# Moving w_1's low halves from VectorE to GpSimd and re-ordering the beginning of a fused attention, gate and MLP kernel

## What was changed

The low halves of all pieces but 2 and 3 are now made on GpSimd; for a piece of w_1 ScalarE writes raw times g back over the raw piece after it has rounded it (`gain_done`), and GpSimd subtracts. Before, VectorE did that product and subtraction in one instruction. In the beginning unit 0's reciprocal sums come before unit 1's maxima, transposes 1 and 2 come together, the scores of unit 3 come before the products with w_val, and the whole attention of unit 3 and the scores of unit 4 come before the first `up`. Unit 3's scores go into the banks of acc, and y goes to SBUF ahead of the moments for two of three sub-tiles. The tables of the first tile become like those of the other tiles, and w_1's pieces are spread over its steps one at a time.

```diff
@@ -39,7 +39,7 @@
 RING = 4
 STAGE = RING + SUB
-LO_ON_DVE = {2, 3, *range(2 * KB, PIECES)}
+LO_ON_DVE = {2, 3}
@@ -50,33 +50,33 @@
 def pv_at(t):
     b = SUB * (t + 1)
-    return {1: 3, 3: 4, 6: 5, 11: 6} if t == 0 else {0: b + 1, 3: b + 2, 10: b + 3}
+    return {2: b + 1, 5: b + 2, 10: b + 3} if t == 0 else {0: b + 1, 3: b + 2, 10: b + 3}
 def qk_at(t):
     b = SUB * (t + 1)
-    return {0: 4, 3: 5, 6: 6, 11: 7} if t == 0 else {0: b + 2, 3: b + 3, 10: b + 4}
+    return {2: b + 2, 5: b + 3, 10: b + 4} if t == 0 else {0: b + 2, 3: b + 3, 10: b + 4}
 def inverses_at(t):
     b = SUB * (t + 1)
-    return {1: 4, 4: 5, 7: 6, 12: 7} if t == 0 else {1: b + 2, 4: b + 3, 11: b + 4}
+    return {0: b + 1, 3: b + 2, 6: b + 3, 11: b + 4} if t == 0 else {1: b + 2, 4: b + 3, 11: b + 4}
 def transposes_at(t):
     b = SUB * (t + 1)
     both = (0, 1)
-    return {1: (4, both), 4: (5, both), 10: (6, both), 13: (7, (0,)), 14: (7, (1,))} if t == 0 else {
-        1: (b + 2, both), 8: (b + 3, (0,)), 9: (b + 3, (1,)), 13: (b + 4, (0,)), 14: (b + 4, (1,))}
+    first = {1: (b + 1, both), 4: (b + 2, both)} if t == 0 else {1: (b + 2, both)}
+    return first | {8: (b + 3, (0,)), 9: (b + 3, (1,)), 13: (b + 4, (0,)), 14: (b + 4, (1,))}
 def conv_at(t):
-    return {6 + j: j for j in range(KB)} if t == 0 else {4 + j: j for j in range(KB)}
+    return {(5 if t == 0 else 4) + j: j for j in range(KB)}
 def taps_at(t):
-    return 6 if t == 0 else 3
+    return 5 if t == 0 else 3
 def sigmoid_at(t):
@@ -84,11 +84,11 @@
 def val_at(t):
-    return {7 + j: j for j in range(KB)} if t == 0 else {6 + j: j for j in range(KB)}
+    return {6 + j: j for j in range(KB)}
 def project_at(t):
-    return {12 + s: s for s in range(SUB)} if t == 0 else {11 + s: s for s in range(SUB)}
+    return {11 + s: s for s in range(SUB)}
 def norm_at(t):
@@ -96,7 +96,7 @@
-W1_AT = {0: 2, 2: 2, 3: 2, 5: 2, 8: 1, 9: 1, 10: 1, 11: 1}
+W1_AT = {0: 2, 1: 1, 2: 1, 4: 1, 5: 1, 6: 1, 7: 1, 8: 1, 9: 1, 10: 1, 11: 1}
 assert EARLY + sum(W1_AT.values()) == PIECES
...
@@ -370,15 +364,15 @@
             sp.dma_start(g_ln[:], g_t).then_inc(gain_here, 16)
             load_piece(2)
             load_piece(3)
+            load_qk(3)
             load_v(2)
             for n in range(KB, 2 * KB):
                 load_piece(n)
-            load_qk(3)
             for n in range(2 * KB, EARLY - 1):
                 load_piece(n)
             load_v(3)
+            load_piece(EARLY - 1)
             load_qk(4)
-            load_piece(EARLY - 1)
             load_v(4)
             load_w2_raw(2)
             load_w2_raw(3)
@@ -387,6 +381,8 @@
             load_w2_raw(0)
             load_w2_raw(1)
             load_qk(5)
+            load_v(5)
+            load_qk(6)
             w1_next = EARLY + SUB
             for t in range(NT):
                 for s in range(NB):
...
@@ -441,6 +438,8 @@
                 pe.wait_ge(norm_done, U + 1)
                 if U == 0:
                     pe.wait_ge(ident_here, 16)
+                if U == SUB:
+                    pe.wait_ge(gate_done, KB)
                 for i in range(HH):
                     cols = slice(i * P, (i + 1) * P)
                     last = pe.transpose(first_t_bank(U)[:, cols],
...
@@ -538,10 +540,13 @@
             def transpose_xn(n, s):
                 pe.wait_ge(xn_done, SUB * n + s + 1)
                 if n == 0:
-                    if s != 1:
+
+                    if s == 0:
                         pe.wait_ge(gate_done, KB)
+                    elif s == 1:
+                        pe.wait_ge(first_t_done, FIRST)
                     else:
-                        pe.wait_ge(h_done, KB)
+                        pe.wait_ge(yout_done, 1)
                 elif s == 0:
                     pe.wait_ge(yout_done, SUB * (n + 1))
                 elif s == 1:
...
@@ -588,18 +593,24 @@
             qk(0)
             qk(1)
             qk(2)
-            for U in range(SUB):
-                transpose_first(U)
-                pv_first(U)
+            transpose_first(0)
+            pv_first(0)
+            transpose_first(1)
+            transpose_first(2)
+            pv_first(1)
+            pv_first(2)
+            qk(3)
             val_first()
-            for s in range(SUB):
-                project_part(s, 0)
-            for s in range(SUB):
-                project_part(s, 1)
-            qk(3)
+            for k in range(2):
+                for s in range(SUB):
+                    project_part(s, k)
             for s in range(SUB):
                 project_part(s, 2)
                 project_part(s, 3)
+                if s == 1:
+                    transpose_first(3)
+            pv_first(3)
+            qk(4)
             for s in range(SUB):
                 transpose_xn(0, s)
             for t in range(NT):
...
@@ -621,8 +631,6 @@
                                 transpose_xn(n, sub)
                     if s > 0:
                         down(t, s - 1)
-                    if t == 0 and s == 0:
-                        transpose_first(3)
                 down(t, NB - 1)
         @block.scalar
@@ -636,6 +644,7 @@
                     act.activation(hi, raw[stage_of(n)], ACT.Copy).then_inc(w_hi_done, 1)
                 else:
                     act.activation(hi, raw[stage_of(n)], ACT.Copy, scale=g_ln[:, k:k + 1]).then_inc(w_hi_done, 1)
+                    act.activation(raw[stage_of(n)], raw[stage_of(n)], ACT.Copy, scale=g_ln[:, k:k + 1]).then_inc(gain_done, 1)
             def split_w2_hi(J):
                 act.wait_ge(w2_raw_in[J % RING], 16 * (J // RING + 1))
@@ -694,11 +703,12 @@
                 if s == 0:
                     wait(act, y_out[n % 2], 16 * SUB * (n // 2))
                     if n == 0:
-
                         act.wait_ge(pv_done, SUB)
-                        act.wait_ge(xn_done, SUB)
                     if n == 1:
                         lo_wait(act, PIECES - 1)
+                if n == 0 and s == SUB - 1:
+
+                    act.wait_ge(xn_done, SUB)
                 act.activation(y[n % 2][:, s, :], y_bank(n, s), ACT.Copy).then_inc(yout_done, 1)
             def round_xt(n, s):
@@ -714,41 +724,46 @@
             exps(0)
             exps(1)
+            first_t_to_sbuf(0)
+            exps(2)
             split_hi(0)
-            exps(2)
-            first_t_to_sbuf(0)
             split_hi(1)
-            round_x(0)
             split_hi(2)
             first_t_to_sbuf(1)
+            round_x(0)
+            first_t_to_sbuf(2)
             split_hi(3)
-            first_t_to_sbuf(2)
+            split_hi(4)
+            split_hi(5)
             round_x(1)
             round_x(2)
             first_tap(0, 0)
             first_tap(0, 1)
-            split_hi(4)
-            split_hi(5)
+            exps(3)
+            split_hi(6)
             gate_sigmoid(0, 0)
             first_tap(0, 2)
-            split_hi(6)
+            split_hi(7)
             gate_sigmoid(0, 1)
             round_h(0, 0)
             first_tap(0, 3)
-            split_hi(7)
+            split_hi(8)
             gate_sigmoid(0, 2)
             round_h(0, 1)
-            split_hi(8)
+            split_hi(9)
             gate_sigmoid(0, 3)
             round_h(0, 2)
+            split_hi(10)
             round_h(0, 3)
-            for n in range(9, EARLY):
-                split_hi(n)
-            exps(3)
+            split_hi(11)
+            first_t_to_sbuf(3)
+            y_to_sbuf(0, 0)
+            y_to_sbuf(0, 1)
             for s in range(SUB):
                 round_xt(0, s)
-            for s in range(SUB):
-                y_to_sbuf(0, s)
+            y_to_sbuf(0, SUB - 1)
+            round_x(3)
+            exps(4)
             w1_next = EARLY
             for t in range(NT):
                 n = t + 1
...
@@ -785,15 +798,9 @@
             dve.memset(minus_half[:], -0.5).then_inc(init_done, 1)
             def split_lo(n):
-                _, k, hi, lo = piece(n)
-                if n == 2 * KB:
-                    dve.wait_ge(gain_here, 16)
+                _, _, hi, lo = piece(n)
                 dve.wait_ge(w_hi_done, n + 1)
-                if n < 2 * KB:
-                    dve.tensor_tensor(lo, raw[stage_of(n)], hi.bitcast(F32), ALU.subtract).then_inc(dve_lo_done, 1)
-                else:
-                    dve.scalar_tensor_tensor(lo, raw[stage_of(n)], g_ln[:, k:k + 1], hi.bitcast(F32), ALU.mult,
-                                             ALU.subtract).then_inc(dve_lo_done, 1)
+                dve.tensor_tensor(lo, raw[stage_of(n)], hi.bitcast(F32), ALU.subtract).then_inc(dve_lo_done, 1)
             def maxes(U):
                 if U >= UNITS:
...
@@ -893,7 +895,7 @@
             def moments(n, s):
                 at = SUB * n + s
-                dve.wait_ge(y_done if n == 0 else yout_done, at + 1)
+                dve.wait_ge(y_done if at == SUB - 1 else yout_done, at + 1)
                 dve.bn_stats(stats[:, s, :], y_source(n, s)).then_inc(bn_done, 1)
```

(95 more changed lines are left out.)

## The program it belongs to

```python
# attention, for each chunk of 32 queries
scores = scale * np.matmul(q_c, k_full.transpose(0, 1, 3, 2))
scores = scores - np.max(scores, axis=-1, keepdims=True)
a = np.exp(scores)
a = a / (np.sum(a, axis=-1, keepdims=True) + 1e-09)
out[:, :, c_start:c_end] = np.matmul(a, v_full)
# x = heads side by side, [4, 768, 512]
for k in range(5):
    gate_pre += conv_w[k][None, None, :] * xp[:, k:k + S, :]
gate = 1.0 / (1.0 + np.exp(-gate_pre))
x = (gate * (x @ w_val)) @ w_out
mu = np.mean(x, axis=-1, keepdims=True)
var = np.mean((x - mu) ** 2, axis=-1, keepdims=True)
xn = (x - mu) / np.sqrt(var + 1e-06) * g_ln
out = x + np.maximum(xn @ w_ch1, 0.0) @ w_ch2      # w_ch1 512x2048, w_ch2 2048x512
```

## Baseline

| | |
|---|---|
| time, median of 3 | 768.91 us |
| the profiled execution's own time | 770.67 us |
| its span | 768.9 us |
| TensorE busy | 743.4 us (97%) |
| VectorE busy | 397.4 us (52%) |
| ScalarE busy | 210.8 us (27%) |
| GpSimd busy | 134.0 us (17%) |

### Its profile

The page is one execution under the profiler, slowest core; times in us unless marked ns, Lnnn a source line. Parts: engine busy times, 40 slices in busy tenths (PEclk is TensorE's granted clock), DMA queues, the critical chain, the costliest instruction groups (busy, mean ns, idle before and its releaser), DMA issues.

```text
span 768.9 us, 14056 instructions
## 1 busy us (share of the span) xinstructions
PE 743.4 (97%) x5904; PEld 665.1 (87%) x5904; DVE 397.4 (52%) x796; ACT 210.8 (27%) x380; POOL 134.0 (17%) x130
## 2 busy tenths in 40 slices
PE   3879999999999999999999999999999999999998
PEld 3859887789988899888988889888998899889897
DVE  4777875566435564366544664356643655123112
ACT  3554533223121323123221232212322223111110
POOL 3424433211110111101120111201111011110000
PEclk9999999999999999999999999999999999999999
DMA  9536954375243442345324552426523433225341
GB/s 326 172 104 200 342 162 161 110 234 165 83 138 115 174 157 89 112 151 196 107 82 151 177 180 83 137 90 200 165 83 103 136 103 105 83 83 165 123 136 69
DMA packets 37870, 110.56 MB, mean 144 GB/s; under 512 B 4528, under 2 KB 4656, under 8 KB 37808
## 3 DMA queue, kind: packets, MB, share of 16 engines
q1 hardware_dynamic: 37808, 109.67, 43.4%
HBM read 94.97 MB, written 14.68 MB: 143 GB/s over the span
## 4 chain that ended last, share of the span: by engine, by line
PE 90%; DVE 6%; issue 1%; ACT 1%; DMA 1%; SPq 0%; POOL 0%; ACTq 0%; DVEq 0%; POOLq 0%
PE acc L418 12%; PE z L418 12%; PE z L420 11%; PE z L419 11%; PE acc L420 11%; PE acc L419 11%; PE m L420 5%; PE m L418 5%; PE m L419 5%; PE m L478 3%; PE scores L434 2%; DVE w_lo L795 1%; DVE gate_xn L885 1%; DMA k<-in_k_t 1%; PE scores L551 1%
## 5 line engine op out<-in xcount | busy, mean ns | idle before, releaser
L919 DVE SCALAR_TENSOR_TENSOR hid_lo<-z,hid_hi 128x384 fp32r<-128x384 f32 x128 | 71.3, 557 | 273.1 <-ACT hid_hi L713 272.8
L418 PE MATMUL z<-xt_hi,w_hi 128*128 128x384 f32 x512 | 173.8, 340 | 2.5 <-DVE xt_lo L914 2.1
L420 PE MATMUL z<-xt_hi,w_lo 128*128 128x384 f32 x512 | 172.7, 337 | 0.0
L419 PE MATMUL z<-xt_lo,w_hi 128*128 128x384 f32 x512 | 172.5, 337 | 0.0
L713 ACT ACTIVATE hid_hi<-z 128x384 fp32r<-128x384 f32 x128 | 62.8, 491 | 358.4 <-PE z L420 358.3
L418 PE MATMUL acc<-w,hid_hi 128*128 128x512 f32 x384 | 154.4, 402 | 0.0
L420 PE MATMUL acc<-w,hid_lo 128*128 128x512 f32 x384 | 152.2, 396 | 0.0
L419 PE MATMUL acc<-w,hid_hi 128*128 128x512 f32 x384 | 151.9, 396 | 0.0
L418 PEld LDWEIGHTS z<-xt_hi,w_hi 128*128 128x128 f32 x512 | 96.4, 188 | 9.2 <-DVE xt_lo L914 2.4
L419 PEld LDWEIGHTS z<-xt_lo,w_hi 128*128 128x128 f32 x512 | 96.4, 188 | 5.3
L420 PEld LDWEIGHTS z<-xt_hi,w_lo 128*128 128x128 f32 x512 | 96.5, 189 | 0.0
(11 more groups left out here) (126 smaller groups left out, 805.2 us busy)
## 6 DMA issues: line engine op xcount, KB each, us to landing
w<-w_kept SPq DMA_DIRECT2D x112, 512.0 KB, 3.3
k<-in_k_t SPq DMA_DIRECT2D x23, 384.0 KB, 5.7
w_kept<-w SPq DMA_DIRECT2D x16, 512.0 KB, 5.2
v<-in_v_w SPq DMA_DIRECT2D x20, 384.0 KB, 5.0
out_y<-y SPq DMA_DIRECT2D x24, 256.0 KB, 4.4
q<-in_q_t SPq DMA_DIRECT2D x23, 256.0 KB, 5.1
stage<-in_w SPq DMA_DIRECT2D x18, 256.0 KB, 4.4
y<-in_w SPq DMA_DIRECT2D x14, 256.0 KB, 4.1
```

The source lines that it names most:

```text
L418: pe.matmul(dst, sh, mh, start=first, stop=False)
L419: pe.matmul(dst, sh, ml, start=False, stop=False)
L420: return pe.matmul(dst, sl, mh, start=False, stop=last)
L919: dve.scalar_tensor_tensor(hid_lo[j % 2][:], z[:, j % 2, 0:TILE], 0.0, hid_hi[j % 2][:].bitcast(F32), ALU.max, ALU.subtract).then_inc(hidl ...
```

## On the chip

The edit saved 0.77% of the run time.

The changed kernel takes 762.59 us (median of 5 runs, 761.9 to 763.92) beside 768.91 us (5 runs, 766.28 to 770.32): ratio 0.9923, 95% interval 0.9901 to 0.9945. The profiled execution has a span of 762.1 us. First part 1 of its page: busy us, share of the span and instructions.

A forecast was written before the change was run, and what follows sets the result against it. The prediction took TensorE as the bound, busy nearly everywhere, with gains only in its holes in the first 150 us. It summed 3 + 3.9 + 1 - 1.5 = 6.4 us saved, giving 762.5 us, range 759.0 to 766.0.

The forecast's parts named there:

- The fourth unit's work as a gift of 3.9 us: Beginning: unit 4's scores (1.12 us), unit 3's transposes (0.82) and product with v (1.99) move into idle time: 3.9 us.
- The first up-projection 3 us earlier: Beginning: the first up-projection starts about 3 us earlier than 53.05 us, near 50.
- the exchange of the first sums and the second maxima: Beginning, VectorE: unit 0's reciprocal sums before unit 1's maxima; with transposes and rounding, first w_val product about 3.5 us earlier.
- two transposes taken together and a later rounding of weights: Beginning: transposes 1 and 2 together, weights rounded later; no own size, part of about 3.5 us for the first w_val product.
- the part that the prediction let cancel: Before the first up-projection: splits and sums leaving VectorE against GpSimd's two splits and ScalarE's y copies; net zero.
- VectorE's relief at 1 us: First tile: VectorE loses twelve w_1 splits, removing most of TensorE's missing 1.1 us in 100 to 120 us; 1 us gained.
- New waits in the first steps at 1.5 us: First tile: first steps lack attention, first down-projection comes behind scores, a rounding and w_2's split; 1.5 us lost.
- The way to the other side: First tile: GpSimd late, each w_1 quarter holds TensorE some 3 us at steps 4, 8, 12; about 771 us; slower 0.04.

## Afterwards

### Why the predicted time was right, and most of its sum was not

**The main cause.** The kernel got faster because TensorE's holes in the first 150 us became shorter, and because the granted clock falls less often behind them: in the first 160 us TensorE stood idle 22.2 us before and 16.6 us after, 5.7 of the 6.8 us by which the two profiled spans differ. Three parts of the change do it. Making the next tile's projection and norm one step earlier in the first tile took, alone, the kernel from 769.03 to 767.04 us (ratio 0.9964): a hole of 1.85 us at the tile's end goes, and in that profile the slow clock behind it (the mean clocks of its runs stayed at 0.993 to 0.997). Moving that tile's twelve low halves of w_1 to GpSimd took, alone, 769.34 to 767.82 us (0.9981). Both together took 769.25 to 765.12 us (0.9948). The rest, to a ratio of 0.9923, some 2 us, is left to the beginning's new order (with the other tables of the first tile), whose holes ahead of the first up-projection no longer bring the clock down in four of five runs. No run had the new beginning alone, so this part is argued and not shown: it is a difference of two kernels whose intervals overlap (0.9932 to 0.9964 and 0.9901 to 0.9945); their single runs hardly meet (763.85 to 766.62 us, and 761.9 to 763.92). How much of it is the clock is open too: at a mean clock of 0.998 the kernel with both parts took 763.85 to 764.61 us, the changed one at 1.0 took 761.9 to 762.75.

**The predicted time fitted; 762.5 was forecast and 762.59 measured.** Of the terms behind it (3 us for an earlier first up-projection, 3.9 us of work moved into idle time, 1 us in the first tile, less 1.5 us of new waits), two have about the right size, one of these for a wrong reason; the others erred in both directions, and two things were left out. That forecast and measurement agree to 0.1 us is luck.

**The fourth unit's work as a gift of 3.9 us: wrong, it is worth nothing.** The prediction counted the transposes and the product with v of the fourth unit and the scores of the fifth in full, as work for idle time. With them put back behind the first up-projection the kernel took 762.37 us, no more than with them. In the beginning they stand in the chain (the copy of the transposes is ahead of y's copies on ScalarE, those are ahead of the moments), and the first up-projection comes 1.9 us later for them, counted from the first product with w_val (26.83 instead of 24.91 us behind it); behind it they had filled waits that now are empty. The step that failed: idle time of TensorE was taken as room, without asking which engine's list the work enters. In the profile of the changed kernel alone the term looks right (the up-projection starts 2.57 us earlier with 3.9 us less work behind it); only the run without the move shows what it is worth.

**The first up-projection 3 us earlier: right in size (53.05 to 50.48 us), wrong in its reason.** The prediction laid it first on the exchange of the first sums and the second maxima, beside two transposes taken together and a later rounding of weights, and let what changes between the first product with w_val and the up-projection cancel. With the exchange undone the first transposes came at 12.89 instead of 10.38 us and the kernel still took 762.41 us: the time was made up before the products with w_val. A part of the 2.57 us is chance: the keys landed 0.7 us earlier in the profile of after (the third unit's scores began at 9.18 instead of 9.87 us; over all ten profiles that is 8.55 to 9.87, old order or new). Counted from these scores, the first product with w_val came 16.6 to 16.7 us later in all five profiles with the old order of the beginning, and 13.6 to 14.5 us later in all five with the new one, the exchange undone or not. From there to the up-projection it is 26.55 us before and 26.83 after, so the part that the prediction let cancel did, with the fourth unit's work in it. How the two transposes taken together and the later rounding share the 2 us and more, no run tells. VectorE's splits in the beginning aren't it: with the low halves back on VectorE it was 26.34 us.

**VectorE's relief at 1 us: too small alone, and far too small in the new plan.** Alone it gave 1.5 us, the 1.08 and 0.38 us that TensorE had waited for a gate and a low half. The changed kernel has other waits in their place, 1.25 us for gates and 0.6 us for low halves, so the term as the prediction meant it, shorter waits in the first tile, doesn't show there. But the relief is a condition of the new plan: with all sixteen low halves put back on VectorE it took 768.03 us (765.89 to 766.54 at full clock). Splits then stood ahead of the transposes of the fifth and sixth unit, and the products with v waited 2.97 and 2.39 us instead of 1.08 and 0.53. The parts of a change needn't add up: taken off the whole, this one costs 5 us, put on the kernel before (the tile's twelve alone) it gives 1.5.

**New waits in the first steps at 1.5 us: near.** They are 0.31, 1.08 and 0.53 us in the profile of the changed kernel, where TensorE came to them at a slow clock, and 1.07, 1.14 and 0.53 us in that of the kernel with the first tile's projection put back by a step, whose beginning is the same and whose clock was full. The way to the other side that the prediction named, GpSimd late with a quarter of w_1 by 3 us, did not come (two waits of 0.3 us), but it is near: with the projection one step later, TensorE came sooner to step 12 and stood 2.99 us for the last low half, and the kernel took 768.96 us.

**Not seen at all: the end of the first tile.** Before, the last normalisation came behind the last step's hidden block in VectorE's list, and TensorE stood 1.85 us ahead of the last transposes. The table of the projection decides that, and the profile showed it: a clock of 0.91 and 18.15 us of work in the 20 us from 140 us on.

**Not seen at all: the clock.** A hole can cost twice, once for itself and once in the products behind it. In the profile of before, 18 products took 5.8 instead of 4.3 us behind the hole at 147 us. With the holes of the kernel before filled by products that nobody reads, and no wait taken away, the clock stayed at 0.999 or more in all runs and the time went from 769.34 to 766.81 us (ratio 0.9974). The runs of the kernel before say the same without any edit: the six of 61 with a mean clock of 0.999 took 766.49 to 767.63 us, the twelve with 0.993 took 770.45 to 771.56. The Trainium skill says in "TensorE: Matmul & The Clock Gate", in the section on what is actually happening, that throttled is the default state and that activity releases it; the filled kernel agrees with it, 1.00 in 145 to 155 us beside 0.99 and 0.67.

### What to carry to other kernels

Idle time of the bound engine is room for work only if the lists of the other engines have it too: follow the moved work through each list, and ask what it stands ahead of. Look for the holes first and read the granted clock in the stretch behind each, since here a hole of 1.85 us took 3.4 us with the slow products behind it. And when a change has several parts, expect them to lean on each other: what a part is worth taken off the whole says little of what it gives alone.

### What the runs showed of the hardware that was not expected

The same hole doesn't always bring the clock down. The hole of 1.85 us at the first tile's end was followed by a clock of 0.67 in the kernel before, and by full clock in the changed kernel with the late projection:

```profile
145.00:150.00 5.00, 3.15 (x20) 2.54 (x19) 4.00 (x5) 2.51 (x5) 1.26 (x1) 1.00 0.45 166
150.00:155.00 5.00, 5.00 (x39) 4.29 (x39) 2.07 (x3) 0.40 (x1) 0.00 (x0) 1.00 0.69 207
```

This makes kernels with holes scatter: 766.21 to 771.62 us for that one, and 765.65 to 767.5 for the one with filled holes.

VectorE and GpSimd slow each other. In the changed kernel one tap of the convolution on VectorE takes 0.63 us by itself, and 1.5 us beside a low half on GpSimd, which itself takes 1.6 us instead of 1.3 (chain, then GpSimd's rows):

```profile
83.71 0.63 DVE gate_xn L887
...
88.61 1.54 DVE gate_xn L887
```

```profile
61.79 1.27 POOL L1002 TENSOR_TENSOR w_lo<-y,w_hi 128x512 fp32r<-128x512 f32 x1
...
88.12 1.61 POOL L1002 TENSOR_TENSOR w_lo<-y,w_hi 128x512 fp32r<-128x512 f32 x1
```

"SBUF — State Buffer" of the Trainium skill states, in its section on who interferes with whom, that a VectorE instruction with two inputs in SBUF contends with a GpSimd instruction that reads SBUF. The taps, which read two tensors there (`x_raw` and `gate_xn`), agree. So do the taps of the beginning, whose second input, `z`, lies in PSUM: beside two low halves of GpSimd, 24.92 to 27.45 us, they took 0.6 us each, and the low halves 1.27 us. The price shows in the chain: the four taps from 86.68 us on took 4.1 us for 2.5, and the 0.94 us that TensorE then waited for a gate stand right behind them. So the move of the low halves gives a part of VectorE's relief back: the mean of the taps into `gate_xn` went from 654 to 693 ns.
